# Two VectorE products moved to Pool, and other places for an expert's weights and for slot tables

## What was changed

Pool now makes `rk` and `mid_w`, at the head of each pair, ahead of its three masks of that pair. The scan `mid_up` waits for `mid_w` of the pair before. The second matrix of expert 5 in the last mixture goes into blocks 9 to 13 of `x_all` and three further rows of 384 numbers in `weights_of` and `weigh_t`, after the third dispatch sum, and no longer into the place of a first-layer matrix; experts 6 and 7 move up by one such place. The three slot tables that are read back and added go into blocks 1 to 6 of `x_all`, and their loads wait until the first-layer products of all 8 experts are done.

```diff
-        comb_more = [t.rearrange("p q t -> p (q t)").rearrange("p (n s) -> p n s", s=NS)
-                     for t in (logit_t[:, 0:NB, :], weigh_t[:, 0:NB, :])] + [disp[:, 0:NT, :]]
+        comb_more = [x_all[:, 1 + 2 * j:3 + 2 * j, :].rearrange("p n d -> p (n d)").rearrange("p (n s) -> p n s", s=NS) for j in range(3)]
...
-        for e in range(5, E):
-            late2[e] = matrix(e1_sb[e - 3][:, :, :].rearrange("p k f -> p (k f)"), FK, DM)
+        for e in range(6, E):
+            late2[e] = matrix(e1_sb[e - 4][:, :, :].rearrange("p k f -> p (k f)"), FK, DM)
+        pair_rows = [t.rearrange("p (n d) -> p n d", d=DM)
+                     for t in (weights_of[:, NT * NS:NT * NS + 2 * DM], weigh_t[:, 0:3, :].rearrange("p q t -> p (q t)"))]
...
         def e2_rows(e, k):
+            if e == 5:
+                return x_all[:, 9 + k, :] if k < 5 else pair_rows[(k - 5) // 2][:, (k - 5) % 2, :]
             return x_all[:, BLOCKS[k], :] if e == 4 else e2_place(e)[:, k, :]
...
             load_e1(sp, 7)
-            for e in range(5, E):
-                sp.wait_ge(slot_hidden_full, e - 4)
+            sp.wait_ge(slot_parts_full, 3)
+            sp.wait_ge(ld_e2[5 % EH], 16)
+            rows5 = e2[5].rearrange("(k p) d -> p k d", p=P)
+            sp.dma_start(x_all[:, 9:14, :], rows5[:, 0:5, :]).then_inc(ld_e2[5 % EH], 16)
+            sp.dma_start(pair_rows[0], rows5[:, 5:7, :]).then_inc(ld_e2[5 % EH], 16)
+            sp.dma_start(pair_rows[1], rows5[:, 7:8, :]).then_inc(ld_e2[5 % EH], 16)
+            for e in range(6, E):
+                sp.wait_ge(slot_hidden_full, e - 5)
                 load_e2(sp, e)
+            sp.wait_ge(slot_hidden_full, E)
             sp.wait_ge(combs_all, 1)
...
-                pe.wait_ge(ld_e2[e % EH], 48 if e == 4 else 16 * (e // EH + 1))
+                pe.wait_ge(ld_e2[e % EH], (16, 48, 64)[(e >= 4) + (e == 5)] if e < 6 else 32)
...
-                if n >= 2:
-                    dve.wait_ge(mid_rows_ready, n - 1)
+                    dve.wait_ge(mid_w_ready, n)
                 V.tensor_tensor_scan(decay[:, 0:SCAN], wrk_sb[i][:, 0:SCAN], ones_at[:, :], 0.0, ALU.mult, ALU.add).then_inc(mid_up_ready, 1)
...
-                V.tensor_tensor(mid_w[n % 2][:, :], rows[:, NC:2 * NC - 1, WHOLE], rows[:, 1:NC, WHOLE], ALU.mult).then_inc(mid_w_ready, 1)
...
-                if n:
-                    dve.wait_ge(bonus_full, 2 * n - 1)
-                V.tensor_tensor(rk[:, :], r, k, ALU.mult).then_inc(rk_ready, 1)
...
             for n in range(PAIRS):
+                i = n % 3
+                r, k = wrk_sb[i][:, 2 * SCAN:2 * SCAN + S], wrk_sb[i][:, 2 * SCAN + S:]
+                pool.wait_ge(ld_rk[i], 16 * (n // 3 + 1))
+                if n:
+                    pool.wait_ge(r_ready, n)
+                    pool.wait_ge(bonus_full, 2 * n - 1)
+                nc.gpsimd.tensor_tensor(rk[:, :], r, k, ALU.mult).then_inc(rk_ready, 1)
+                rows = decay[:, :].rearrange("p (g m) -> p g m", m=ROW)
+                pool.wait_ge(mid_up_ready, n + 1)
+                if n >= 2:
+                    pool.wait_ge(mid_rows_ready, n - 1)
+                nc.gpsimd.tensor_tensor(mid_w[n % 2][:, :], rows[:, NC:2 * NC - 1, WHOLE], rows[:, 1:NC, WHOLE], ALU.mult).then_inc(mid_w_ready, 1)
                 for s in range(3):
                     pool.wait_ge(a_copied, 3 * n + s + 1)
```

## The computation

```python
# 1: heads
cur = u * outer(k_t, v_t)
y_t = r_t @ (state + cur)
state = w_t[:, None] * state + outer(k_t, v_t)
# 2: x is 3072 x 384; rows with x @ w_skip > 0 go to the expert of their largest logit
out = x;  out[rows] = x[rows] + gate * (relu(x[rows] @ w1[e]) @ w2[e])
# 3: 8 experts of 4 slots
logits = x @ phi
d = softmax(logits, axis=0);  slot_input = d.T @ x
slot_out[e] = relu(slot_input[e] @ w1[e]) @ w2[e]
c = softmax(logits, axis=1);  return c @ slot_out
```

## Baseline

| | |
|---|---|
| median of 3 runs | 382.63 us (382.22 to 382.67) |
| the profiled execution, its own time | 380.99 us |
| its span in the trace | 379.2 us |
| PE busy | 351.0 us, 93% |
| DVE busy | 281.0 us, 74% |
| ACT busy | 221.1 us, 58% |
| Pool busy | 115.5 us, 30% |
| DMA | 97.58 MB, mean 257 GB/s |
| mean granted TensorE clock | 0.979 |

### Profiler output for the unedited kernel

The page is one execution under the profiler, slowest core; times in us unless marked ns, Lnnn a source line. Parts: engine busy times, 40 slices in busy tenths (PEclk is TensorE's granted clock), DMA queues, the critical chain, the costliest instruction groups (busy, mean ns, idle before and its releaser), DMA issues.

```text
span 379.2 us, 14811 instructions
## 1 busy us (share of the span) xinstructions
PE 351.0 (93%) x5880; PEld 269.0 (71%) x5880; DVE 281.0 (74%) x564; ACT 221.1 (58%) x681; POOL 115.5 (30%) x179
## 2 busy tenths in 40 slices
PE   6799899999899999989999999999999999999880
PEld 5688777777777788665777777777777777655360
DVE  7999999999999834695677676767676767650281
ACT  3768788877788874324565656565656566411060
POOL 4443322233322260063333322223333222463000
PEclk9789999999999999989999999999999999999996
DMA  8987755667656997104067399595959697969738
GB/s 304 415 313 249 275 214 202 218 256 260 256 210 195 397 409 290 67 2 136 22 229 312 121 367 335 239 336 206 338 203 320 215 338 301 388 197 384 277 154 344
DMA packets 31267, 97.58 MB, mean 257 GB/s; under 512 B 4030, under 2 KB 14378, under 8 KB 29690
## 3 DMA queue, kind: packets, MB, share of 16 engines
q1 hardware_dynamic: 29434, 93.81, 66.5%
q0 software_dynamic: 1792, 3.17, 2.7%
HBM read 85.53 MB, written 11.45 MB: 256 GB/s over the span
## 4 chain that ended last, share of the span: by engine, by line
PE 49%; DMA 7%; DVE 6%; issue 2%; POOL 1%; ACT 1%; SPq 0%; DVEq 0%; POOLq 0%
PE a_bank L762 19%; PE y_bank L771 18%; DMA combs<-free_rows,put_i 5%; PE a_bank L627 2%; DMA weights_of<-combs 2%; DVE x_all L1540 2%; PE sums_bank L695 1%; PE a_bank L822 1%; PE y_bank L588 1%; PE y_bank L583 1%; PE ktok_bank L635 1%; PE sums_bank L635 1%; PE y_bank L595 1%; DVE free_rows L1524 1%; POOL combs L1596 0%
## 5 line engine op out<-in xcount | busy, mean ns | idle before, releaser
L771 PE MATMUL y_bank<-w_sb,work 128*32 128x192 f32 x1664 | 78.6, 326 | 0.4 <-ACT work L1121 0.4
L762 PE MATMUL a_bank<-w_sb,work 128*32 128x256 f32 x1248 | 77.9, 382 | 0.1
L771 PEld LDWEIGHTS y_bank<-w_sb,work 128*32 128x32 f32 x1664 | 65.3, 110 | 8.2 <-DVE work L1386 0.8
L1576 POOL TENSOR_SCALAR_AFFINE_SELECT a_sb<-a_sb 128x512 f32<-128x512 f32 x48 | 43.0, 908 | 87.7 <-ACT a_sb L1006 87.7
L762 PEld LDWEIGHTS a_bank<-w_sb,work 128*32 128x32 f32 x1248 | 42.3, 109 | 25.7 <-issue 13.2
L1094 ACT ACTIVATE work<-work 32x96 f32<-32x96 f32 x108 | 30.4, 281 | 41.3 <-PE a_bank L762 39.0
L1016 ACT ACTIVATE bonus_v<-v_sb,bonus 128x48 f32<-128x48 f32 x192 | 45.1, 321 | 14.0 <-DVE x_all L1250 13.9
L1430 DVE TENSOR_TENSOR ys<-work 32x192 f32<-32x192 f32 x104 | 36.3, 349 | 9.9 <-ACT work L1121 9.2
L1386 DVE STREAM_TRANSPOSE work<-hid 128x256 f32<-128x256 f32 x53 | 23.6, 445 | 25.4 <-PE y_bank L771 23.3
L562 PE MATMUL a_bank<-r_in,k_in 64*128 64x128 f32 x384 | 31.9, 302 | 0.1
L562 PEld LDWEIGHTS a_bank<-r_in,k_in 64*128 64x128 f32 x384 | 25.5, 198 | 6.4 <-issue 5.8
(11 more groups left out here) (311 smaller groups left out, 575.7 us busy)
## 6 DMA issues: line engine op xcount, KB each, us to landing
w_sb<-in_moe_w SPq DMA_DIRECT2D x20, 1536.0 KB, 8.4
e_sb<-in_moe_w SPq DMA_DIRECT2D x9, 1536.0 KB, 12.1
wrk_sb<-in_wrk SPq DMA_DIRECT2D x16, 768.0 KB, 6.7
wrk_sb<-in_wrk SPq DMA_DIRECT2D x15, 780.0 KB
v_sb<-in_vt SPq DMA_DIRECT2D x16, 288.0 KB, 3.0
tokens<-x_all SPq DMA_DIRECT2D x4, 1152.0 KB, 21.3
out<-x_all SPq DMA_DIRECT2D x12, 384.0 KB, 3.9
x_all<-in_moe_w SPq DMA_DIRECT2D x2, 1536.0 KB, 11.7
```

Source lines behind the costliest of these rows:

```text
L762: last = nc.tensor.matmul(out[SUB * g:SUB * (g + 1), 0:FB], x[:, kk, :], w1_sb[j][:, kk, FB * g:FB * (g + 1)], start=(kk == 0), stop=(kk = ...
L771: last = nc.tensor.matmul(bank[4][SUB * g:SUB * (g + 1), 0:YW], h_t[:, SUB * k:SUB * (k + 1)], w2_sb[j][:, k, d:d + YW], start=(b == 0), s ...
L1576: nc.gpsimd.affine_select(out=x, in_=x, compare_op=ALU.is_gt, fill=0.0, base=0, pattern=[[0, 2], [0, 2], [1, C]], channel_multiplier=-1).t ...
```

## Forecast, written ahead of the run

DVE paced the heads at 8.10 us a pair; afterwards a two-pair loop through Pool would allow 7.85 us. Saving 3.3 us over some 13 pairs plus 1.5 us at the end, 4.8 us, gave 377.8 us, range 372.0 to 381.8 us.

## Measured

The edit cost 3.5% of the run time.

| | before | after |
|---|---|---|
| median | 382.33 us (381.6 to 383.41, 10 runs) | 395.47 us (394.55 to 398.89, 9 runs) |
| the profiled execution, its own time | 380.99 us | 398.04 us |
| its span | 379.2 us | 396.3 us |
| first scan of the last pair of heads begins | 123.13 us | 136.90 us |
| first slot product of the last stage | 337.4 us | 352.5 us |

The ratio is 1.0353, with a 95% interval of 1.0326 to 1.0379: 13.1 us slower. Of it, 13.8 us are there when the last pair of heads begins and 15.1 us when the last stage begins.

A forecast was written before the change was run, and what follows sets the result against it.

The forecast's parts named there:

- That DVE was the limit, and what lay behind it: Heads' recurrences: DVE sets the 8.10 us pace; without the moved work it needs 7.05 us, TensorE about 7.45 us.
- 7.05 us from a scan to r_in's end: First part of the two-pair loop through Pool: from a scan to the end of r_in, 7.05 us, scans not slowing.
- A mask that it did read: Pool's mask took 0.64 us in one place and 1.51 us under a scan, read as Pool slowing beside DVE.
- The loop through mid_w: Pool does masks, rk, mid_w; the scan two pairs on waits for mid_w: 15.7 us for two pairs, 7.85 us for one.
- to the end of the last a_sb copy: Second part of the two-pair loop: from r_in's end to the last a_sb copy's end, 4.2 us.
- the masks behind it: Third part of the two-pair loop: Pool's masks after the last a_sb copy, 0.7 to 1.5 us.
- The start: Pairs of heads: the forecast counted its 3.3 us saving over some 13 pairs and named no separate term for the start.
- The places: Last stage: expert 5 loaded after the third dispatch sum ends queued bytes some 3 us earlier; TensorE's slot products cap the gain at 1.5 us.
- The strongest way to slower: DVE throttles Pool's two-input product to 4 us; two-pair loop 17.1 us, 8.55 us a pair, about 387 us; slower overall 0.10.

## Looking back

### Why the prediction was wrong

The forecast was 377.8 us, range 372.0 to 381.8 us; measured were 395.47 us. The main cause: while Pool multiplies r by k (rk), r_in, the product of r and the decays that DVE makes next, with both inputs in SBUF, stands still. It took 2.51 us instead of 0.93 us, 1.6 us a pair, and the product taken from DVE had cost only 0.87 us a pair. The pair became 9.01 us instead of 8.10 us: 6.30 us up to r_in, 2.51 us of r_in, and 0.20 us until the next scan, which waits for mid_w.

**That DVE was the limit, and what lay behind it: right.** The forecast said that TensorE would allow about 7.45 us a pair if DVE were freed of rk. With rk made by nobody a pair took 7.56 us with TensorE busy for 99% of it, and the kernel 375.8 us.

**The failed step: 7.05 us from a scan to r_in's end.** There the forecast gave every DVE instruction its usual length and charged all contention to Pool, whose rk it put at 2.6 us. Measured were 8.81 us, 1.58 us of it r_in's wait, and rk took Pool 1.80 us. The forecast's reason, that the scans don't slow (1.77 us), held for the scans (1.78 us, once 1.81 us, in the changed kernel): the second scan starts before the mask beside it. It was no ground for r_in, which starts behind Pool's product. In these traces the two engines take turns, and the one that starts first keeps the other out until it ends. How long r_in is held is in the timelines of four kernels:

| kernel | Pool's instruction ends after r_in's start | r_in over 0.93 us |
|---|---|---|
| the change | 1.69 us | 1.58 us |
| the change, mid_w ahead of rk | 1.25 us | 1.14 us |
| only rk on Pool | 1.09 us | 0.98 us |
| Pool copies r instead of rk | 0.69 us | 0.57 us |

The difference is the same 0.11 to 0.12 us each time: r_in begins to work about when Pool ends. The trace of before had the sign, in k_in, the product of k and the decays: 0.96 us in the first pair, with no mask beside it, and 1.27 us in most later ones, where a mask is still running when it starts (in the second row until 63.30 us). The forecast did not name that row.

```profile
8.32 0.96 DVE L1230 TENSOR_TENSOR k_in<-wrk_sb,decay 128x768 f32<-128x768 f32 x1
...
62.85 1.27 DVE L1230 TENSOR_TENSOR k_in<-wrk_sb,decay 128x768 f32<-128x768 f32 x1
...
64.71 0.93 DVE L1234 TENSOR_TENSOR r_in<-wrk_sb,decay 128x768 f32<-128x768 f32 x1
```

A mask that it did read, 1.51 us from 19.09 us on, looks like the same wait and not like a slower Pool: it ended 0.42 us after the scan that it had met (18.41 to 20.18 us).

The Trainium skill states this turn-taking as a rule, in "SBUF — State Buffer", section "SBUF: two separate sides": a Vector instruction with two SBUF inputs and a GpSimd instruction that reads SBUF share an exclusive lock, the first one holds it for the whole instruction and the other is blocked. By that rule r_in's hold is the rest of Pool's instruction, and the table agrees to 0.12 us. Its section "Who interferes with whom" exempts a Vector instruction with at most one SBUF input (outside the two-port modes); the chunk-state scan, which reads one input from PSUM, took its normal 0.74 us in the middle of Pool's 2.51 us product with rk alone on Pool.

**The loop through mid_w: a real loop, with its terms mis-sized.** The forecast saw that the scan two pairs on waits for Pool's masks, rk and mid_w in turn, and gave that loop 15.7 us. It took 18.0 us (the scans that begin at 64.84 and 82.87 us):

| step | forecast, us | measured, us |
|---|---|---|
| a scan to r_in's end | 7.05 | 8.81 |
| to the end of the last a_sb copy | 4.2 | 3.81 |
| the masks behind it | 0.7 to 1.5 | 2.60 |
| rk | 2.6 | 1.83 |
| mid_w | 0.35 | 0.93 |

mid_w computes five numbers but is shut out by r_in until that ends. The consequence was not in the forecast at all: ACT copies mid_rows, which it spreads from mid_w, first in each pair, so its later copies slip. The first a_sb copy then ends just too late for the mask to start before the second scan, the mask is held through the scan (2.03 us, against 0.82 us with mid_w ahead of rk), and rk slides to where it covers the whole wait of r_in. The two moves don't simply add: rk alone on Pool cost 6.1 us, mid_w alone gained 0.9 us, and with only mid_w put ahead of rk in Pool's queue the changed kernel took 386.4 us, 9.0 us less. What is left then is explained by rk on Pool and the places: 6.1 - 1.9 = 4.2 us, against the 4.6 us by which 386.4 us is above the runs of before beside it, or 4.1 us above before's 382.33 us. So of the 13.1 us some 6.1 are rk on Pool, 9.0 are mid_w behind it, and the places give back 1.9.

**The start: no saving foreseen, but a loss found.** The fifth pair begins at 37.8 us instead of 34.0 us; even rk alone on Pool brings it to 37.6 us. The same turns are in it: the first k_in took 2.30 us instead of 0.96 us, behind Pool's first rk. These 3.8 us and eleven pairs at 0.91 us more make the 13.8 us by which the last pair begins late.

**The places: right.** The forecast of 1.5 us less for expert 5's earlier load and the tables was met: with that part alone the kernel took 380.2 us, 1.9 us less (0.3% to 0.7%). In that trace the table adds begin 1.2 us sooner, counted from the first slot product; the rest of the 1.9 us is not located. The forecast let the table reads start when they did before; they start 1.5 us later after the first slot product, and still that sum came out.

**The strongest way to slower: the right side for the wrong reason.** It put 8.55 us a pair and 387 us down to Pool's product being slowed to 4 us. That product never took more than 2.6 us in any run; the time was lost first on the engine that was to be relieved.

### What to carry to other kernels

Before moving an elementwise pass from DVE to Pool, count for every DVE instruction that can meet it how many of its inputs lie in SBUF: here one with two that started second waited until Pool's instruction ended, and those with one input in PSUM didn't wait. 0.87 us were taken away and 1.58 us given back. Whether the move would gain with Pool's product placed beside DVE's instructions on PSUM alone was not tried; there is little room, for those in the loop, the x_all add (0.73 us) and the chunk-state scan (0.74 us), are shorter than the product (1.80 us). A small result that others wait for goes ahead of the long pass in Pool's queue; here that order alone was worth 9.0 us. A kernel that leaves the moved work out (375.8 us here) tells first what the move can give at most.

### What the runs showed of the hardware

- Pool's 128x768 product of two inputs took 1.80 us when nothing held it, its 128x768 copy 0.82 us, DVE's product 0.93 us.
- With one SBUF and one PSUM input, DVE's instructions (0.74 us for the chunk-state scan, 0.73 to 0.76 us for the x_all add) kept their times beside Pool in every run.
- A scan, too, can be the one that waits: with rk alone on Pool, one first scan of sixteen took 3.21 us instead of 1.78 us, as its shortest, median and longest times show:

```profile
L1205 DVE TENSOR_TENSOR_SCAN decay<-wrk_sb,ones_at x16: 1781/1783/3214, 4.3 to 129.4; 128x780 f32<-128x780 f32 x16
```

The trace books such a wait as busy time of the instruction that waits, not as idle time ahead of it. Here the sign was a mean that grew without a change of shape: r_in's from 929 to 2334 ns.
